# Attention and two MLPs on one core: first x loaded alone, weights copied ahead of the tokens' exponential, their sum by halving on POOL

### What does this kernel compute?

```python
scores = scale * np.matmul(x, state.transpose(0, 1, 3, 2))
a = np.exp(scores - scores.max(-1, keepdims=True))
a /= a.sum(-1, keepdims=True) + 1e-09
xread = np.matmul(a, state)
scores2 = scale * np.matmul(state, x.transpose(0, 1, 3, 2))
a2 = np.exp(scores2 - scores2.max(-1, keepdims=True))
a2 /= a2.sum(-1, keepdims=True) + 1e-09
sread = np.matmul(a2, x)
x = np.concatenate([xread, sread], axis=2)      # then (B*S, H*D)
x = ((x @ w_a) * (x @ w_b)) @ w_out             # first MLP
h = x @ w_in2
out = (h - np.tanh(h)) @ w_out2                 # second MLP
```

### What was edited?

The loads of batch 1's x each wait until the same part of batch 0's x has landed. The states of batches 4 to 7 are loaded from SP's queue behind batch 1's x, no longer from ScalarE's. The states' transposes go through the ring of banks, between the second and third part of x of batches 0 and 1, and ScalarE multiplies by the scale as it copies them; later places no longer scale, and the tokens' inverse sum takes the scale back. ScalarE copies the state weights (a2t) ahead of the tokens' exponential. POOL adds up the tokens' 32 exponentials by five halvings, and VectorE's sum is gone. The states' maximum is negated in the reduction itself, so its scaling is gone too. The order of VectorE's program is otherwise as it was.

```diff
         for i in range(B + 1):
             if i < B:
                 for u in range(KC):
+                    if u == 2 and i < 2:
+                        note(("t", i), stt_copied, i + 1)
                     note(("x", i, u), xt_copied, KC * i + u + 1)
...
+            def load_state(b):
+                rows = slice((b % 4) * NS, (b % 4 + 1) * NS)
+                sp.dma_start(sn[rows, b // 4, :].rearrange("n (h d) -> n h d", h=H),
+                             state_v[b, :, :, :]).then_inc(s_loaded[b // 4], 16)
+
             def load_x(i):
                 for u in range(KC):
-                    if i > 1:
+                    if i == 1:
+                        sp.wait_ge(x_loaded[0][u], 16)
+                    elif i > 1:
                         sp.wait_ge(x_ready, KC * (i - 2) + u + 1)
...
             load_x(0)
             load_x(1)
+            for b in range(B // 2, B):
+                load_state(b)
             load_x(2)
...
+            def add_up(i):
+                v = a1[i % 2][:, :, :].rearrange("p c (h n) -> p (c h) n", n=NS)
+                pool.wait_ge(exp1_done, i + 1)
+                half = NS // 2
+                if i > 0:
+                    pool.wait_ge(eps1_done, i)
+                pool.tensor_tensor(halves[:, :, 0:half], v[:, :, 0:half], v[:, :, half:NS], ALU.add).then_inc(halved, 1)
+                for k in range(1, 5):
+                    half //= 2
+                    pool.wait_ge(halved, 5 * i + k)
+                    pool.tensor_tensor(halves[:, :, 0:half], halves[:, :, 0:half], halves[:, :, half:2 * half],
+                                       ALU.add).then_inc(halved, 1)
...
             for i in range(1, B + 1):
+                add_up(i - 1)
                 normalise(i - 1)
                 if i + 2 < B:
                     unstage(i + 2)
...
             def state_transposes(grp):
                 pe.wait_ge(s_loaded[grp], 64)
+                ring_wait(("t", grp))
                 for u in range(KC):
-                    mm = pe.transpose(st_ps[grp][:, u * P:(u + 1) * P], sn[:, grp, u * P:(u + 1) * P], ident[:, :])
-                mm.then_inc(stt_mm, 1)
+                    mm = pe.transpose(bank_of(("t", grp))[:, u * P:(u + 1) * P], sn[:, grp, u * P:(u + 1) * P], ident[:, :])
+                mm.then_inc(ring_mm, 1)
...
             def scores(i):
-                pe.wait_ge(stt_copied, 2)
+                pe.wait_ge(stt_copied, 1 + i // 4)
...
-            for grp in range(2):
-                state_transposes(grp)
             for i in range(B + 1):
                 if i < B:
-                    x_transposes(i)
+                    x_transposes(i, (0, 1))
+                    if i < 2:
+                        state_transposes(i)
+                    x_transposes(i, (2, 3))
...
             def copy_state(grp):
-                act.wait_ge(stt_mm, grp + 1)
-                act.copy(stt[:, :, grp * P:(grp + 1) * P], st_ps[grp][:, :].rearrange("p (u m) -> p u m", u=KC)).then_inc(stt_copied, 1)
+                act.wait_ge(ring_mm, ring_count(("t", grp)))
+                act.mul(stt[:, :, grp * P:(grp + 1) * P],
+                        bank_of(("t", grp))[:, :].rearrange("p (u m) -> p u m", u=KC), SCALE).then_inc(stt_copied, 1)
...
-                act.activation(a1[i % 2][:, :, :], a1[i % 2][:, :, :], ACT.Exp, scale=SCALE).then_inc(exp1_done, 1)
+                act.activation(a1[i % 2][:, :, :], a1[i % 2][:, :, :], ACT.Exp).then_inc(exp1_done, 1)
...
-            for b in range(B):
+            for b in range(B // 2):
                 load_state(b)
-            for grp in range(2):
-                copy_state(grp)
             for i in range(B + 1):
                 if i < B:
                     copy_x(i, 0)
                     copy_x(i, 1)
+                if i < 2:
+                    copy_state(i)
...
                 if i > 0:
+                    copy_a2(i - 1)
                     exp_tokens(i - 1)
-                    copy_a2(i - 1)
...
             def invert_tokens(i):
-                dve.wait_ge(exp1_done, i + 1)
-                dve.reduce_sum(sum1[:, :], a1[i % 2][:, :, :].rearrange("p c (h n) -> p (c h) n", n=NS),
-                               AX_X).then_inc(sum1_done, 1)
-                dve.wait_ge(sum1_done, i + 1)
-                dve.tensor_scalar(eps1[:, :], sum1[:, :], EPS, None, ALU.add).then_inc(eps1_done, 1)
+                dve.wait_ge(halved, 5 * (i + 1))
+                dve.tensor_scalar(eps1[:, :], halves[:, :, 0:1].rearrange("p g n -> p (g n)"), EPS, SCALE, ALU.add, ALU.mult).then_inc(eps1_done, 1)
...
             def max_states(i):
                 for e in range(2):
                     dve.wait_ge(st_copied, 2 * i + e + 1)
-                    dve.reduce_max(max2[:, e:e + 1], st[:, e, :], AX_X).then_inc(max2_done, 1)
-                    dve.wait_ge(max2_done, 2 * i + e + 1)
-                    dve.tensor_scalar(bias2[:, e:e + 1], max2[:, e:e + 1], -SCALE, None, ALU.mult).then_inc(bias2_ready, 1)
+                    dve.tensor_reduce(bias2[:, e:e + 1], st[:, e, :], AX_X, ALU.max, negate=True).then_inc(bias2_ready, 1)
```

More of the change, by code:

```diff
@@ L75, in build @@
         s_loaded = [sem(f"s_loaded_{g}") for g in range(2)]
-        stt_mm, stt_copied = sem("stt_mm"), sem("stt_copied")
+        stt_copied = sem("stt_copied")
         x_loaded, x_ready = [[sem(f"x_loaded_{r}_{u}") for u in range(KC)] for r in range(2)], sem("x_ready")
@@ L80, in build @@
         st_mm, st_copied = sem("st_mm"), sem("st_copied")
-        max2_done, bias2_ready, exp2_done = sem("max2_done"), sem("bias2_ready"), sem("exp2_done")
+        bias2_ready, exp2_done = sem("bias2_ready"), sem("exp2_done")
         eps2_done, inv2_ready = sem("eps2_done"), sem("inv2_ready")
         max1_done, shifted, exp1_done = sem("max1_done"), sem("shifted"), sem("exp1_done")
-        sum1_done, eps1_done, inv1_ready, a1_ready = sem("sum1_done"), sem("eps1_done"), sem("inv1_ready"), sem("a1_ready")
+        halved, eps1_done, inv1_ready, a1_ready = sem("halved"), sem("eps1_done"), sem("inv1_ready"), sem("a1_ready")
         a2t_copied, at_dve, at_act = sem("a2t_copied"), sem("at_dve"), sem("at_act")
@@ L162, in build @@
         reads = sb(attn, "reads", [P, 2, D])
-        max1, sum1, eps1, inv1 = (sb(attn, n, [P, QC * H]) for n in ("max1", "sum1", "eps1", "inv1"))
-        max2, bias2, sum2, eps2, inv2 = (sb(attn, n, [P, 2]) for n in ("max2", "bias2", "sum2", "eps2", "inv2"))
+        max1, eps1, inv1 = (sb(attn, n, [P, QC * H]) for n in ("max1", "eps1", "inv1"))
+        halves = sb(attn, "halves", [P, QC * H, NS // 2])
+        bias2, sum2, eps2, inv2 = (sb(attn, n, [P, 2]) for n in ("bias2", "sum2", "eps2", "inv2"))
         attn.close()
@@ L414, in state_transposes, with x_transposes @@
                 pe.wait_ge(s_loaded[grp], 64)
+                ring_wait(("t", grp))
                 for u in range(KC):
-                    mm = pe.transpose(st_ps[grp][:, u * P:(u + 1) * P], sn[:, grp, u * P:(u + 1) * P], ident[:, :])
-                mm.then_inc(stt_mm, 1)
-            def x_transposes(i):
-                for u in range(KC):
+                    mm = pe.transpose(bank_of(("t", grp))[:, u * P:(u + 1) * P], sn[:, grp, u * P:(u + 1) * P], ident[:, :])
+                mm.then_inc(ring_mm, 1)
+            def x_transposes(i, us):
+                for u in us:
                     pe.wait_ge(x_ready, KC * i + u + 1)
@@ L659, in exp_states @@
                 act.wait_ge(bias2_ready, 2 * i + e + 1)
-                act.activation(a2[:, e, :], st_ps[e][:, :], ACT.Exp, bias=bias2[:, e:e + 1], scale=SCALE,
+                act.activation(a2[:, e, :], st_ps[e][:, :], ACT.Exp, bias=bias2[:, e:e + 1],
                                accum_out=sum2[:, e:e + 1]).then_inc(exp2_done, 1)
```

### What did one profiled run look like?

How to read it: one execution, slowest core, us unless ns; L and a number is a source line. 1 busy time by engine, 2 the same in 40 slices (tenths; PEclk the granted TensorE clock), 3 DMA queues, 4 the chain that set the end, 5 groups by cost and what they waited for, 6 DMA issues and landing times.

```text
span 1481.4 us, 20319 instructions
## 1 busy us (share of the span) xinstructions
PE 1442.5 (97%) x7840; PEld 1154.8 (78%) x7840; DVE 781.9 (53%) x1273; ACT 595.1 (40%) x1116; POOL 91.8 (6%) x78
## 2 busy tenths in 40 slices
PE   5779999999999999999999999999999999999998
PEld 4669777777777777777788888888888888888887
DVE  4875333333333434343476656566565665656565
ACT  5853332333232323233354434444443444434443
POOL 3532000000101000012000000000000000000000
PEclk9999999999999999999999999999999999999999
DMA  7551001000111101011120101010010100001000
GB/s 213 186 189 40 29 4 40 19 25 27 45 33 40 45 27 64 8 51 48 45 86 0 58 0 57 0 57 0 0 57 0 57 0 29 28 0 43 0 29 15
DMA packets 36865, 62.77 MB, mean 42 GB/s; under 512 B 4288, under 2 KB 27840, under 8 KB 33728
## 3 DMA queue, kind: packets, MB, share of 16 engines
q1 hardware_dynamic: 34432, 61.09, 12.4%
q10 hardware_dynamic: 2368, 0.79, 0.2%
HBM read 39.85 MB, written 22.02 MB: 42 GB/s over the span
## 4 chain that ended last, share of the span: by engine, by line
PE 92%; DVE 1%; ACT 1%; issue 0%; DVEq 0%; ACTq 0%
PE bank L25 30%; PE bank L27 29%; PE bank L26 29%; PE bank L501 3%; DVE neg L987 0%; DVE g L989 0%; DVE neg L979 0%; DVE abl L937 0%; ACT third L797 0%; ACT h L796 0%; DVE wcl L921 0%; DVE gl L973 0%; ACT gh L792 0%; DVE mask L981 0%; ACT wch L737 0%
## 5 line engine op out<-in xcount | busy, mean ns | idle before, releaser
L792 ACT CAST gh<-g 128x512 fp32r<-128x512 f32 (+1 forms) x144 | 86.0, 597 | 310.9 <-DVE g L989 310.9
L935 DVE TENSOR_TENSOR ab<-ab,bank 128x512 f32<-128x512 f32 (+1 forms) x108 | 71.1, 658 | 206.6 <-PE bank L27 206.5
L979 DVE SCALAR_TENSOR_TENSOR neg<-third,h 128x512 f32<-128x512 f32 (+1 forms) x144 | 95.4, 663 | 150.4 <-ACT third L797 150.3
L25 PE MATMUL bank<-abh,wo 128*128 128x512 f32 (+1 forms) x432 | 163.1, 378 | 0.4 <-DVE abl L937 0.3
L26 PE MATMUL bank<-abl,wo 128*128 128x512 f32 (+1 forms) x432 | 162.9, 377 | 0.0
L27 PE MATMUL bank<-abh,wo 128*128 128x512 f32 (+1 forms) x432 | 162.9, 377 | 0.0
L25 PE MATMUL bank<-ath,swh 128*128 128x512 f32 x384 | 155.4, 405 | 0.0
L27 PE MATMUL bank<-ath,swl 128*128 128x512 f32 x384 | 150.2, 391 | 0.0
L26 PE MATMUL bank<-atl,swh 128*128 128x512 f32 x384 | 149.3, 389 | 0.0
L973 DVE TENSOR_TENSOR gl<-g,gh 128x512 fp32r<-128x512 f32 (+1 forms) x144 | 95.4, 662 | 91.4 <-ACT gh L792 91.4
L755 ACT CAST abh<-ab 128x512 fp32r<-128x512 f32 (+1 forms) x108 | 64.4, 596 | 174.0 <-DVE ab L935 174.0
(11 more groups left out here) (115 smaller groups left out, 2978.3 us busy)
## 6 DMA issues: line engine op xcount, KB each, us to landing
x_stage<-in_x_dram SPq DMA_DIRECT2D x32, 256.0 KB, 5.3
x_d<-y SPq DMA_DIRECT2D x8, 1024.0 KB, 5.0
x_raw<-x_d SPq DMA_DIRECT2D x8, 1024.0 KB, 6.3
out_dram<-y SPq DMA_DIRECT2D x8, 1024.0 KB, 4.5
at_d<-at SPq DMA_DIRECT2D x8, 512.0 KB, 3.6
at_raw<-at_d SPq DMA_DIRECT2D x8, 512.0 KB, 5.8
stage<-in_moe_w_in_dram SPq DMA_DIRECT2D x16, 256.0 KB, 3.1
stage<-in_moe_w_out_dram SPq DMA_DIRECT2D x16, 256.0 KB, 3.7
```

Source lines behind the costliest of these rows:

```text
L25: pe.matmul(out, w_hi, m_hi, start=first, stop=False)
L792: act.copy(gh[(f - 1) % 3][:, 0:n], g[(f - 1) % 2][:, 0:n]).then_inc(g_high, 1)
L935: dve.tensor_tensor(ab[:, 0:n], ab[:, 0:n], hid[1][:, 0:n], ALU.mult).then_inc(ab_done, 1)
L979: dve.scalar_tensor_tensor(out=neg[s][:, 0:n], in0=third[s][:, 0:n], scalar=1.0, in1=h[s][:, 0:n], op0=ALU.subtract, op1=ALU.mult).then_in ...
```

### How fast was the old version?

| | |
|---|---|
| time, median of 3 | 1482.66 us (1482.31 to 1484.28) |
| the profiled execution: time, span | 1483.6 us, 1481.4 us |
| PE busy | 1442.5 us (97%) |
| DVE busy | 781.9 us (53%) |
| ACT busy | 595.1 us (40%) |
| POOL busy | 91.8 us (6%) |
| granted TensorE clock, mean | 0.999 |

### What was expected?

VectorE was taken to set the attention stage's pace; about +1.9 us per batch gave +15 us over eight, plus 1 for the weight split, minus 5.5 at the start: about +10, so 1492.5 us, range 1484 to 1499.

### What happened to the run time?

New time over old: 1.0095, so slower.

The changed kernel took 1496.89 us in the median of 4 runs (1494.37 to 1498.5), the kernel before, beside it, 1482.53 us (1482.31 to 1484.28). The ratio is 1.0095, with a 95% interval of 1.0079 to 1.011: slower by 14.4 us. The profiled execution of the changed kernel took 1496.14 us, with a span of 1494.3 us against 1481.4 before.

A forecast was written before the change was run, and what follows sets the result against it.

The forecast's parts named there:

- That VectorE sets the pace and the end feels it in full: Attention stage: VectorE busy but for 0.86 us per batch; TensorE nearly always busy from about 82 us, so changes reach the end.
- The cost of the sum: Tokens' sum in each attention batch: POOL's halving and its waits take 2.2 to 3.0 us against VectorE's 1.22.
- The exponential behind the copy of the weights: Tokens' exponential on ScalarE, each batch: behind the 1.05 us copy, it ends 0.3 to 0.5 us later against the shift.
- The two small scalings: VectorE in each attention batch: two mostly overlapped scalings removed, saving about 0.15 us.
- The start: Before the first scores: x first and half the states bring scores near 10 us, not 17.15; about 5.5 us gain remains.
- The split of weights on POOL: Attention batch 5: POOL's splitting of weights may add 1 us.
- The strongest way to a gain: POOL's five additions pass in about 1.4 us, period stays 8.5 us, only the start's gain is left: 1477 us; faster 0.11.

### Why was the prediction right?

The direction, the reason and the range held; the forecast was 1492.5 us (1484 to 1499), the measurement 1496.89.

**The main cause.** The kernel became slower because POOL's five halvings take 3.3 us where VectorE's one reduction took 1.22, and VectorE, whose program has the tokens' inverse ahead of the next batch's maxima, now waits for them, 3.46 us in four of the eight batches and 4.7 to 5.4 in the others; an undisturbed batch became 1.72 us longer (10.21 against 8.49). With the sum put back on VectorE and all the rest of the change kept, the kernel took 1477.19 us, ratio 0.9959 to the kernel before; with POOL's sum alone put into the kernel before it took 1500.66 us, ratio 1.0119.

**That VectorE sets the pace and the end feels it in full: right, with one reading too early.** TensorE is not busy nearly all the time from 82 us on, as I read it, but from the first MLP on, at 91.17 us (from 84 to 86 us it was busy for 0.10 us). The first matmul of the first MLP moved from 91.17 to 104.13 us, by 12.96 us, and the span grew by 12.9 us. With the change VectorE is no longer the busy engine: the batch is held by a loop in which VectorE waits for POOL, POOL for ScalarE's exponential, that for TensorE's transposes, and those for VectorE.

**The cost of the sum: right in kind, too small.** I put 2.2 to 3.0 us for it, at the rate of POOL's multiplication (1.91 us for 1024 elements) and with up to 0.24 us for each wait on its own result. Measured: 1.29, 0.72, 0.45, 0.29 and 0.24 us for 512 down to 32 elements, and 0.07 us for each wait. From the longest and the shortest, (1290 - 243) / 480 gives 2.18 ns per element, and 243 - 32 x 2.18 leaves 0.17 us that each instruction costs whatever its size; five of those are 0.9 us that the rate left out. The multiplication, whose second input is one number for 32 elements, was the wrong row for the rate (1.87 ns). The Trainium skill, GPSIMD Engine Reference, Elementwise — side-by-side cycle accounting, gives an addition of two tensors as 1.96 times slower on GpSimd than on VectorE, measured at 2048 elements; the trace agrees: a subtraction of two tensors of 128x1024 took POOL 2.37 us and VectorE 1.21.

**The exponential behind the copy of the weights: in three steps, not in all.** I charged 0.3 to 0.5 us in each of eight batches, 3.2 us in all. At the full clock it starts 0.04 us after the shift ends, because the copy of the weights begins before that. In the first step it waits 0.87 us (the shift ended at 17.77 us and the exponential began at 18.64), and in the two last steps, where the copy waits for TensorE's transposes at 1.2 GHz, 1.60 and 2.01 us. That makes 4.5 us, and the size came out near by luck: the clock, which brings most of it, was not in the forecast.

**The two small scalings: worth more than forecast.** I took 0.15 us per batch for them. With POOL's sum alone a batch took 10.64 us, with the whole change 10.21; with VectorE's sum and the rest of the change 8.06 us against 8.49 of the kernel before. Both pairs differ by 0.43 us, and it lies where the scalings stood: from the addition ahead of the tokens' inverse to the next score transposes it was 2.74 us (51.18 to 53.92) in the kernel before, and 2.31 (53.77 to 56.08) in the kernel after. In sum, 1.72 us per batch against 1.9 forecast, 13.8 against 15 us.

**The start: right.** 5.5 us forecast, 5.59 measured at the first score transposes; 0.87 us of it was given back by the first exponential.

**The split of weights on POOL: about 1 us forecast, but the step lost less than the others.** In one batch POOL splits weights of the first MLP, and the halving has to wait for that: 1.31 us more than in an undisturbed batch. But the kernel before lost 1.92 us in that step in another way (last section), which is gone. So the step grew by 1.11 us, 0.61 less than the 1.72 of the others.

**What the sum lacked.** The low clock: TensorE, which now idles longer (from 40 to 60 us it was busy for 13.7 us, before the change for 15.9), ran at 1.2 GHz in much of the stretch from 78 to 109 us. With transposes put into its idle time that nothing reads, the same kernel took 1491.97 us, ratio 1.0056 in place of 1.0095. The cost comes in through ScalarE's new order. In the two last steps the exponential came 5.01 and 5.85 us after the start of the score transposes, against 3.41 in an undisturbed batch; with TensorE filled and the clock up, it was 3.41 in the last step again. With POOL's sum alone put into the kernel before, where the exponential stands ahead of the copy, the clock fell as well, but in a step with transposes as slow the loss was 0.47 us (11.11 against 10.64), where the changed kernel lost 1.68 (11.89 against 10.21). The account to the first MLP is then 13.8 (eight batches) + 0.4 (the last step has no maxima, so no scalings to save) - 5.6 (start) + 0.9 (first exponential) - 0.6 (split) + 4.1 (low clock in the two last steps) = 13.0 us, against 12.96 measured.

The strongest way to a gain, five additions in 1.4 us so that only the start counts, failed on the 3.3 us that they took. Moving the states' maxima ahead of the inverse, so that they run while POOL adds, took the kernel to 1494.31 us only, not clear of the spread of the runs: the period fell by about 0.5 us, and then the loop through POOL's multiplication held the batch.

### What carries over to other kernels?

Moving work off the engine that sets the pace gains only if that engine doesn't have to wait for the result before its next work; ask where in its program the reader stands, and time the moved work as a latency, not as a load. A tree of small instructions costs its fixed part once a level, so take that from rows of two sizes, with operands of the same kind. And where a stage becomes longer with TensorE idle in it, look at the granted clock of the stretches that follow: the wait can cost more than its length. An order that costs nothing at the full clock can cost when what it waits for runs at the lower one: the copy ahead of the exponential did so here, 1.2 us in one batch.

### What did the runs show of the hardware?

POOL and VectorE held each other up in places where neither waited for the other's data. In the kernel before:

```profile
65.54 2.37 POOL L378 TENSOR_TENSOR wo<-stage,wo 128x1024 fp32r<-128x1024 f32 x1
...
65.71 2.23 DVE L854 TENSOR_SCALAR eps<-sum 128x2 f32<-128x2 f32 x1
```

The addition to two numbers a partition, 0.16 us in the other batches, took 2.23 us: it ended 0.03 us after POOL's subtraction. In the kernel after:

```profile
100.68 1.91 POOL L397 TENSOR_TENSOR a<-a,inv 128x1024 f32<-128x1024 f32 x1 [0.69 <-DVE inv L904]
100.81 2.86 DVE L949 TENSOR_TENSOR wcl<-wab,wch 128x1024 fp32r<-128x1024 f32 x1
```

The subtraction, which takes 1.21 us when it comes first (at 104.99 us; there it was POOL's own subtraction, begun 0.06 us later, that took 3.39 us in place of 2.37), took 2.86, and ended 1.08 us after POOL's multiplication. It is no part of the 14.4 us: in the kernel before the same subtraction ended 1.07 us after that multiplication, and from the end of the tokens' inverse to its end it was 3.07 us in both. VectorE's maxima, on the other hand, took 1.28 us beside POOL's halving, and the same 1.28 at 12.70 us in the kernel after, where they began with POOL idle. The Trainium skill, SBUF — State Buffer, Who interferes with whom, says that VectorE instructions with two SBUF inputs, and some copies and tensor_scalar forms, contend with GpSimd for a shared pair of ports, and the one that comes second waits for the whole of the other; these rows agree.

The low clock has no fixed place: in the kernel before it came at about 92 us for 3 us, with VectorE's sum kept first at about 72 us, in the kernel with the maxima moved at about 35 us, and with filled idle time once for some 3 us. What decides the moment wasn't tried.
